# Routing rows loaded from GpSimd's queue, two logit products a chunk instead of three, and ScalarE's expert work in another order

## The diff under test

`load_rows` leaves SP. POOL issues the five row loads, each behind waits for the stores of the first 2, 2, 2, 3 and 4 batches, with a semaphore each; its constants come behind them. SP waits for the last row load before the expert weights.

The low part of `w_route` becomes nine more columns: `w_both` holds high and low, `w_high` the high part and nine columns of zeros. A chunk is then two products with 18 columns (`w_both` by `xrT_hi`, `w_high` by `xrT_lo`). The two halves are added when the logits are turned: the transpose becomes a float32 product with `both_parts`, two identity matrices on top of each other. VectorE prepares this with five instructions instead of two, and TensorE waits for all five before its first transpose. The last group's products come ahead of the logits of the last but one. `keep_busy` after the ranks runs 15 times instead of 19. ScalarE rounds `w2` first and an expert's own `o2` eighth behind it.

```diff
-BUSY_RANKS, BUSY_SLOTS, BUSY_GATHER, BUSY_SCATTER = 19, 14, 3, 28
+BUSY_RANKS, BUSY_SLOTS, BUSY_GATHER, BUSY_SCATTER = 15, 14, 3, 28
-X_APART = 2700
+X_APART = 2600
-ROWS = {24: 0, 26: 1, 28: 2}
-MORE_ROWS = 33
+ROWS = ((0, TT // 6, 2), (TT // 6, TT // 3, 2), (TT // 3, TT // 2, 2), (TT // 2, 3 * SEQ // P, 3), (3 * SEQ // P, TT, 4))
...
@@ SP
-                if s in ROWS:
-                    n = ROWS[s]
-                    load_rows(0, n * (TT // 6), (n + 1) * (TT // 6), 2 * GROUPS)
-                if s == MORE_ROWS:
-                    load_rows(1, TT // 2, 3 * SEQ // P, 3 * GROUPS)
-            load_rows(2, 3 * SEQ // P, TT, STEPS)
+            sp.wait_ge(rows_in[-1], 16)
             for n in range(len(pieces)):
                 load_piece(n)
@@ POOL
-            for i in range(XO_SLOTS):
-                pool.wait_ge(xo_stored[i], 16 + stored_by(i, STEPS))
+            x_tiles = x_rows.rearrange("(t p) c -> p t c", p=P)
+            for n, (t0, t1, batches) in enumerate(ROWS):
+                for i in range(XO_SLOTS):
+                    pool.wait_ge(xo_stored[i], 16 + stored_by(i, batches * GROUPS))
+                pool.dma_start(x_all[:, t0:t1], x_tiles[:, t0:t1]).then_inc(rows_in[n], 16)
@@ ACT
             act.wait_ge(tables_ready, 2)
-            o2_high(0, 0, 16)
             with act.Fori(0, E // 2) as ee:
...
                         a.activation(w2_hi[:, part], w2_raw[i][:, part], ACT.Copy).then_inc(w2_hi_ready, 1)
+                    o2_high(e, i, ee * 16 + 16)
...
-                    if i == 0:
-                        o2_high(e + 1, 1, ee * 16 + 16)
-                    else:
-                        with act.If(ee < E // 2 - 1):
-                            o2_high((e + 1) % E, 0, ee * 16 + 32)
@@ DVE
-            v_.tensor_copy(w_route_hi[:], w_route[:]).then_inc(route_w_split, 1)
+            dve.wait_ge(ident_made, IDENT_STEPS)
+            v_.tensor_copy(w_both[:, :, 0], w_route[:]).then_inc(route_w_split, 1)
+            v_.tensor_copy(w_high[:, :, 0], w_route[:]).then_inc(route_w_split, 1)
+            v_.tensor_scalar(w_high[:, :, 1], w_route[:], 0.0, None, ALU.mult).then_inc(route_w_split, 1)
+            v_.tensor_tensor(both_parts[:], ident[0:2 * (E + 1), 0:E + 1], ident[0:2 * (E + 1), E + 1:2 * (E + 1)], ALU.add)                .then_inc(route_w_split, 1)
             dve.wait_ge(route_w_split, 1)
-            v_.tensor_tensor(w_route_lo[:], w_route[:], w_route_hi[:].bitcast(F32), ALU.subtract).then_inc(route_w_split, 1)
+            v_.tensor_tensor(w_both[:, :, 1], w_route[:], w_both[:, :, 0].bitcast(F32), ALU.subtract).then_inc(route_w_split, 1)
@@ PE
-            pe.wait_ge(route_w_split, 2)
-            firsts = (0, TT // 2, 3 * SEQ // P)
+            pe.wait_ge(route_w_split, 5)
+            firsts = [t0 for t0, _, _ in ROWS]
...
-                mm(dst, w_route_hi[:, c], xrT_hi[g % 2][:, c, cols], start=(c == 0), stop=False)
-                mm(dst, w_route_lo[:, c], xrT_hi[g % 2][:, c, cols], start=False, stop=False)
-                i = mm(dst, w_route_hi[:, c], xrT_lo[g % 2][:, c, cols], start=False, stop=(c == DC - 1))
+                mm(dst, w_both[:, c].rearrange("p k e -> p (k e)"), xrT_hi[g % 2][:, c, cols], start=(c == 0), stop=False)
+                i = mm(dst, w_high[:, c].rearrange("p k e -> p (k e)"), xrT_lo[g % 2][:, c, cols], start=False, stop=(c == DC - 1))
...
-                    last = nc.tensor.transpose(L_ps[:, t * (E + 1):(t + 1) * (E + 1)], logits_t[:, t * P:(t + 1) * P],
-                                               ident[0:E + 1, 0:E + 1])
+                    last = mm(L_ps[:, t * (E + 1):(t + 1) * (E + 1)], logits_t[:, t * P:(t + 1) * P], both_parts[:],
+                              start=True, stop=True)
...
-            transpose_logits(len(ROUTE_GROUPS) - 2)
             for c in range(DC):
                 route_product(len(ROUTE_GROUPS) - 1, c)
+            transpose_logits(len(ROUTE_GROUPS) - 2)
             transpose_logits(len(ROUTE_GROUPS) - 1).then_inc(logits_done, 1)
```

## The program it belongs to

```python
# attention: batch 4, 8 heads, seq 576, head_dim 64; half of the heads plain windows of 32, half dilated by 4
attn_out = _attn_ref(q, k, v)
x = attn_out.transpose(0, 2, 1, 3).reshape(2304, 512)
# routing and experts (N 2304, D 512, E 8, F 1024)
do_compute = (x @ w_skip) > 0
logits = x[do_compute] @ w_gate
e_idx = np.argmax(logits, axis=1)
gate_w = softmax(logits)[chosen]
y[mask_e] = gate_w[mask_e, None] * (np.maximum(x[mask_e] @ w1[e], 0) @ w2[e])
x[do_compute] += y
# feed-forward, 1536 wide
out = (sigmoid(x @ w_gate2) * (x @ w_val)) @ w_out
```

## Where the time went without the edit

| | us |
|---|---|
| three runs | 737.32, 730.75, 736.82 |
| median | 736.82 |
| the profiled execution, whole | 730.28 |
| its span | 728.7 |
| TensorE busy | 693.7 (95%) |
| VectorE, ScalarE, GpSimd busy | 444.2, 317.2, 335.2 |
| DMA | 94.35 MB, mean 129 GB/s |

### One profiled run, no edit

One profiled execution on the slowest core, in us unless ns is written; L12 is line 12 of the kernel. 1 busy time (PEld: TensorE's weight loads), 2 busy tenths in 40 slices (PEclk: granted clock), 3 DMA queues, 4 the chain that ended last, 5 costly groups with the idle time before them and its releaser, 6 DMA issues. The chain is left out here.

```text
span 728.7 us, 14563 instructions
## 1 busy us (share of the span) xinstructions
PE 693.7 (95%) x5122; PEld 620.8 (85%) x5123; DVE 444.2 (61%) x952; ACT 317.2 (44%) x579; POOL 335.2 (46%) x352
## 2 busy tenths in 40 slices
PE   5999788899999998899999999999999999999997
PEld 4878548799999987799899988999999889999996
DVE  6777546573552764955556697655566975656551
ACT  4989440441231551543334364433343644343332
POOL 5544001432322342255455876454558764646531
PEclk9999998999999999999999999999999999999999
DMA  8984695794573925211111133211111022101002
GB/s 350 337 283 122 204 375 177 237 340 169 220 266 140 332 97 170 74 54 44 44 33 54 59 106 112 73 44 44 35 54 57 30 104 71 58 30 59 30 0 87
DMA packets 42713, 94.35 MB, mean 129 GB/s; under 512 B 5732, under 2 KB 14948, under 8 KB 41504
## 3 DMA queue, kind: packets, MB, share of 16 engines
q1 hardware_dynamic: 40656, 89.69, 35.4%
q0 software_dynamic: 2000, 3.91, 1.5%
HBM read 83.90 MB, written 12.32 MB: 132 GB/s over the span
## 5 line engine op out<-in xcount | busy, mean ns | idle before, releaser
L1474 PE MATMUL prod<-xs_hi,ab_hi 128*128 128x384 f32 x490 | 167.7, 342 | 2.6 <-DVE sig L1283 0.9
L1475 PE MATMUL prod<-xs_hi,ab_lo 128*128 128x384 f32 x490 | 165.5, 338 | 0.0
L1479 PE MATMUL prod<-xs_lo,ab_hi 128*128 128x384 f32 x490 | 126.2, 338 | 1.7 <-DVE xs_lo L1191 1.7
L748 POOL TENSOR_TENSOR w<-u,p_sb 128x384 f32<-128x384 f32 x35 | 36.5, 1042 | 160.1 <-issue 152.2
L1474 PEld LDWEIGHTS prod<-xs_hi,ab_hi 128*128 128x128 f32 x490 | 92.1, 188 | 19.4 <-ACT xs L870 5.1
L1475 PEld LDWEIGHTS prod<-xs_hi,ab_lo 128*128 128x128 f32 x490 | 91.9, 188 | 8.8
L1479 PEld LDWEIGHTS prod<-xs_lo,ab_hi 128*128 128x128 f32 x490 | 88.9, 188 | 2.4 <-DVE xs_lo L1191 2.4
L1503 PE MATMUL out_ps<-o_hi,h_lo 128*128 128x512 f32 x216 | 85.7, 397 | 0.0
L1502 PE MATMUL out_ps<-o_lo,h_hi 128*128 128x512 f32 x216 | 85.6, 396 | 0.0
L1501 PE MATMUL out_ps<-o_hi,h_hi 128*128 128x512 f32 x216 | 85.3, 395 | 0.0
L1443 PEld LDWEIGHTS H_ps<-xgT,w_sb 128*128 128x128 f32 x704 | 80.2, 192 | 2.7 <-DVE xgT L1129 1.9
(11 more groups left out here) (201 smaller groups left out, 1339.9 us busy)
## 6 DMA issues: line engine op xcount, KB each, us to landing
w_sb<-w_dram SPq DMA_DIRECT2D x32, 512.0 KB, 6.6
w_raw<-w_dram SPq DMA_DIRECT2D x32, 512.0 KB, 7.3
ab<-gv_dram SPq DMA_DIRECT2D x36, 384.0 KB, 2.9
ab<-gv_dram SPq DMA_DIRECT2D x36, 128.0 KB, 3.0
xb<-x_rows SPq DMA_DIRECT2D x18, 256.0 KB, 5.2
out_dram<-o_sb SPq DMA_DIRECT2D x18, 256.0 KB, 2.0
k_sb<-kT_dram SPq DMA_DIRECT2D x3, 1280.0 KB, 8.3
v_raw<-v_dram SPq DMA_DIRECT2D x3, 1280.0 KB, 9.3
```

What stands on the lines that cost most here:

```text
L748: g_.tensor_tensor(w5[:], u2[:], p5_sb[:], ALU.add).then_inc(w5_ready, 1)
L1474: mm(dst[:, 0:HB], ab_hi[at][:, w, c], xs_hi[:, x - 1, c], start=(c == 0), stop=False)
L1475: mm(dst[:, 0:HB], ab_lo[at][:, w, c], xs_hi[:, x - 1, c], start=False, stop=False)
L1479: last = mm(dst[:, 0:HB], ab_hi[at][:, w, c], xs_lo[:, x - 1, c], start=False, stop=(c == 1))
```

## On the chip

The edit saved 0.79% of the run time.

The changed kernel takes 729.63 us (median of 18 readings, 721.68 to 735.74), the kernel before 735.0 on the same chip (18 readings, 730.31 to 738.07). The ratio is 0.9921, with a 95% interval of 0.9896 to 0.9947: 5.8 us less, between 3.9 and 7.6. Ratios here are of readings in the chip's faster state alone, which leaves out the three highest of the changed kernel; the two medians as they stand give 0.9927. The profiled execution took 726.26 us with a span of 724.5, against 730.28 and 728.7: 4.2 us less.

A forecast was written before the change was run, and what follows sets the result against it. Routing's end was taken as one chain: SP's queue, last stores, last row load, 11.57 us of TensorE. Gains 2.4 + 0.8 + 0.7 = 3.9 us took the median 736.82 to 732.9, span 724.8; range 724.9 to 737.3.

The forecast's parts named there:

- SP's queue: Before routing: without four row loads ahead of it, SP's last store is issued 2.5 us sooner, by 82.8.
- Landing: Last stores before routing: landed 4.2 us after the last issue's end instead of 4.87, at 87.0 (86.5 to 87.7).
- POOL's load: Last row load, issued by POOL: 1.15 us to issue, 0.8 more than SP's; TensorE can go on at 94.2.
- Who is last at tile 13: Routing: TensorE is due at tile 13 at 93.7 or 92.7, so rows at 94.2 come last by 0.5 to 1.5.
- The clock at routing's start: TensorE's idle time before routing shrinks to 1.8 us; if the clock does not fall, the first group saves another 1.0.
- Tile 13 to the last logits: End of routing: cheaper products and the new order, less dearer logits, take 10.8 us instead of 11.57; gain 0.8.
- Slot table: After the ranks: four fewer `keep_busy` calls gain 0.7 us; 0 if the clock stays down longer.
- ScalarE's order at zero: First expert: rounding `w2` first gains 0, since VectorE stands behind the second gather's rows in either order.
- SP's new wait: First expert weights, issued at 94.2 instead of 90.6, land by 117.5, ahead of the first gather at about 118; cost 0.
- all savings add: Rival, chance 0.10: stores, start, products, clock and table savings add, less dearer logits, to 7.0 us; time 729.8.
- Rows late: Rival, chance 0.17: POOL's last load costs the gather's price, TensorE waits 5 us, slow clock adds 3.3; 4.0 slower, 740.8.
- Nothing that lasts: The third rival, chance 0.15: routing ends sooner, but the first expert's wait on later weights grows; gain 0 to 1, 736.5.

The follow-up runs named there:

- c2: The changed kernel with the fourth group's logits ahead of the last group's products again; one execution only, 729.8 us, no ratio.
- a4: The changed kernel with ScalarE's old order; ratio 0.9982 against the kernel before.
- b1: The changed kernel with one more SP wait, so the first feed-forward weight loads (`ab`) go out behind the second gather's landing; ratio 0.9908.
- b2: The changed kernel with `keep_busy` after the ranks back at 19 calls; ratio 0.9961.
- b4: The changed kernel with ten more `keep_busy` calls right behind the last logits, ahead of the ranks; ratio 0.9956.
- c4: The changed kernel with the `ab` loads behind the second gather's landing, the same edit run a second time; ratio 0.994, median 728.52 us.
- b3: The changed kernel with logits turned by one-instruction transposes, 18 wide, and the halves added on VectorE; ratio 0.9945.
- a2: The changed kernel with the row loads put back into SP's queue; ratio 0.9988 against the kernel before.
- c3: The changed kernel with logits transposed and added on VectorE, and `ab` loads behind the second gather's landing; ratio 0.9894, median 723.51 us.
- a3: The kernel before with ScalarE's new order alone; ratio 0.9997.
- c1: The kernel before with SP's one extra wait alone, holding the `ab` loads behind the second gather's landing; ratio 0.9983.
- a1_pool_rows: The kernel before with only the row loads moved to POOL's queue, and SP's wait ahead of the weights; ratio 0.9973.

## Afterwards

### Why the prediction was right, point by point

The forecast was 732.9 us, the range 724.9 to 737.3, with a span of 724.8; measured are 729.6 and 724.5. The chain that it named in routing was right, but not which of its ends comes last. Up to the slot ids it had 3.9 and 4.58 were won. That the span fits to 0.3 us is in good part luck, errors that cancel: 0.7 more in routing, 0.7 at the first gather less 0.9 before the first product, 2.4 in the first expert that it had at zero, 2.6 lost to the clock at 280. The forecast of the median stood on 736.82, the middle one of three readings; eighteen give 735.0, which is 1.8 of the 3.3 us that it is off. The range is 12.4 us wide, over twice the effect, so that the median fell into it says little. Its upper end is called the third rival's 737.3, but that rival's own figures are 736.5 and at most 736.8.

- **SP's queue: right.** Last store out by 82.8; measured 82.77, with attention ending at the same moment. The sum of the four loads' 0.62 held (7.98 - 5.44 = 2.54).
- **Landing: 1.4 too long.** It had the stores in at 87.0, and POOL's load went out at 85.63, 2.86 behind the end of the last store's issue and not 4.2. The term was set between the median store's 3.7 and the 4.87 before, and it moves more than that: 2.12 to 3.76 us in the ten kernels with the loads on POOL, 3.62 to 4.90 in the four with them on SP. What sets it inside these ranges stays open.
- **POOL's load: right in kind, price near its lower bound.** Its issue takes 0.87, not 1.15, its rows are in 6.67 after its start (6.39 to 6.67 in nine kernels, 8.51 in c2), against SP's 6.40 from issue to use. The gather's price for each 128 rows does not hold for a plain load: five times the rows, and less time. The Trainium skill (SBUF — State Buffer, the "DVE blocks DMA" trap) would have a stall only beside VectorE's two-port copies. A subtraction out of PSUM ran at 85.79 to 86.48, nearly all of it inside this issue, and in all ten kernels this issue takes 0.87 and that of the 512 rows 0.77, whatever VectorE does beside them; so no stall beside a subtraction is seen, as by the rule. What a copy in that mode would do, no run here shows.
- **Who is last at tile 13: wrong in this profile.** The prediction had the rows last, at 94.2, by 0.5 to 1.5. They were in at 92.30 and TensorE came at 93.34. TensorE's side was right to 0.4 (93.7): routing's start 78.24 (78.7; five instructions at 0.09 each, not 0.2), group periods 4.28 and 5.43 (4.29 and 5.37), four logits 0.98 (0.93). It failed by the sum of the two terms above: 1.4 of landing and 0.5 of the load. The order is not fixed: in a4, b1, b2, b4 and c4 TensorE is last too, in c2, the same up to this tile, the rows are, by 2.81.
- **The clock at routing's start: left open, and no term of the sum.** Tile 13 was put at 93.7 if it fell again and 92.7 if it stayed up after 1.8 us of idle time. It fell, after 1.99 of idle time where before it was 2.93, which cost about 1 us: where it did not fall (a4, b1, b2, b4), attention to last logits is 25.80 to 25.83, after 26.87. The length of the idle time alone does not decide it: it was 1.37 in those four and 1.37 in c4, where it fell (the first eight transposes take 1.70 us instead of 1.09).
- **Tile 13 to the last logits: right,** 10.86 for 10.8. The new order's 0.9 in it was measured alone.
- **Slot table: right,** 0.61 for 0.7, and in the way it was meant: 30 instructions mostly at the low clock. The step read the clock's rise at about 117.6 out of the earlier trace rows; 0.79 as a mean of 0.50 and 1.00 over 116 to 118 puts it at 116.8, which the forecast did not hang on. Not foreseen was that the clock, when it rises sooner, pays the same without the edit, and that it would fall again behind the slot table: 0.89 back before the first `H_ps`.
- **First gather: missed, 0.68.** See the last section.
- **ScalarE's order at zero: right alone, wrong in company.** The step said that VectorE stands behind the second gather in either order, and "if that cover were gone, `w2` could gain the 1 us". Its failure is in taking the gather's lateness as given. The table in the experiments shows that it hangs on when the `ab` loads go out, and these moved here because the gate table came late behind a fallen clock, which is no sure effect of the change.
- **SP's new wait: right at zero.** TensorE waits for no weights; the first `H_ps` waits 0.78 for VectorE's copies.
- **The median.** "6.5 above the lowest, which no row explains": attention's end moves by 8 us and the closing part by 2.6 from one execution to the next. What makes attention end early or late stays open; the traces show TensorE idle there without a releaser, 0.4 us in all after (end at 77.33) and 5.6 in b1 (85.36).

Of the rivals, "all savings add" lies by its time (729.8) on the median measured, but not by its mechanism: the waits for VectorE that it counted as gone are in the trace. "Rows late" did not come by its cause, POOL's price; its second half is real, at less than its 3.3 us: 1.33 to 2.81 us of waiting cost some 1.5 more through the clock (b3, c2), 0.56 to 0.91 nothing (a2, c3). "Nothing that lasts" is out by its mechanism: no wait on the weights is in the trace of the first expert.

### What to carry to other kernels

Before a load is moved off a full queue, find who comes next to last: here TensorE stood close behind the rows, so that with the move alone it became the last at tile 13, and with the cheaper products alone the rows stayed the last. When a transfer is late, look at what else goes out within a microsecond of it and not only at its own issue; a wait that holds the others back a little can be worth more than an earlier start. And with an engine whose clock falls when idle, each edit is to be read in the stretch that it touches and counted from an event that moves with it, in more than one profile where it can be had, since the clock and the phase before can shift the total by more than the edit.

### What the runs showed of the hardware

**POOL's first DMA costs more.** The first gather of a kernel whose POOL has issued no DMA yet takes 1.72 to 1.73 us to issue (before, a2, a3, c1), behind plain loads on POOL 1.09 (the other ten). Its rows are taken 4.06 to 4.10 us from its start in the four and 3.42 to 3.52 in the ten. The first line is before's, the second that of a1_pool_rows:

```profile
121.81 1.73 POOL L685 DMA_INDIRECT landing<-x_rows,idx_g  x1 [0.99 <-POOL idx_g L682]
```
```profile
120.92 1.09 POOL L675 DMA_INDIRECT landing<-x_rows,idx_g  x1 [0.94 <-POOL idx_g L672]
```

Whether it is the first DMA's own cost or something that the earlier loads leave behind, the runs don't tell apart. The 2048 ns in the earlier trace rows is not this one but the last gather, at 280.69, so the issue varies for other causes too.

**Plain loads on POOL.** 0.77 to 0.87 us each for 384 to 640 rows, SP's 0.38. The Trainium skill (DMA: Bandwidth & Descriptors, Latency and other measured facts) gives a first byte after about 1 us on this path and 0.6 on SP's. The 1280 KB load lands 6.4 to 6.7 us from its issue in nine kernels with it on POOL (8.5 in c2) and 6.2 to 6.6 in the four with it on SP: the middle ones differ with the same sign, but by under 0.4, and the two spreads overlap.

**The clock falls beside work that looks full.** At 116 to 118 TensorE is shown busy for the whole stretch and its clock is 0.50. So it is at 80 to 82 before, but there it had fallen in the idle time ahead. The fall behind the slot table is in after, a2, b1, b2, b4, c2, c3 and c4 and not in before, a1, a3, a4, b3 and c1. What decides it stays open.
